# A three-stage fp32 kernel on one core: stores cut by rows, weights split earlier at the stage borders, and another order of the folded matrix work in the attention stage

## The chip, the cores and the metric

The kernel runs on one core of a Trainium2 chip. The metric is the device time of one execution in microseconds; the median of the runs before the change is 2282.91 us.

## What is computed

The reference runs three stages one after the other:

```python
# 1 attention: B, H, S, D = 4, 8, 768, 48, one state [D, D] per batch and head
for t in range(S):
    y[:, :, t] = einsum('bhd,bhde->bhe', q[:, :, t], state)
    v_old = einsum('bhde,bhd->bhe', state, kt)
    state = state + bt * einsum('bhd,bhe->bhde', kt, vt - v_old)
# 2 experts: N, D, E, F = 3072, 384, 8, 1024
P = exp(logits - max); 8 times: rows to sum 1, columns to sum N / E
for e in range(E):
    out += P[:, e:e + 1] * (maximum(x @ w1[e], 0.0) @ w2[e])
# 3 bilinear
h = ((x @ w1) * (x @ w2)) @ w3
return h @ w_out
```

The kernel computes `w3 @ w_out` once (v3o, 1024 x 384) and uses `ab @ v3o` in the third stage. That product is called the fold below.

## The kernel before, in words

**Precision.** Large products run with fp32r operands split in two: `_hi` is the rounded copy that ScalarE (ACT) makes, `_lo` is the rest, made by VectorE (DVE) or GpSimd (POOL). Each product is three matmuls: hi hi, lo hi, hi lo.

**Attention.** The sequence is cut into chunks of 64 tokens, and a body works on GROUP = 2 chunks; there are GROUPS = 6 bodies, all unrolled (`loop`). The 32 heads sit in slots, so each step of TensorE (PE) is a run of many small matmuls (48 to 64 rows, 32 to 64 columns). Body g needs the inverse of a 32 x 32 triangular block per slot, which DVE builds in `invert` one body ahead, in 31 steps of two instructions; between the steps it does the other DVE work of body g at places named in `WHERE` (`update0` is the first update of the state, at step 10 or 8). The chain is: `take_blocks` (DVE, wants the gram matrices copied by ACT), `lengths` (one square root on ACT, L370), `norms` (DVE, from L504), `invert`, `give_blocks`, then on PE `compose` (L728, L731), `read_state`, `write`, `grow` (all at L764), and the update on DVE (L579). For the bodies ahead PE turns k and q (`turn`, L662) and makes their products (`grams`, L676; `products`, L688), each a run of small matmuls. The PSUM banks go round in the order written in `body_steps` and `first_steps`.

**The fold** is cut into 80 units: 16 "turn" units (4 transposes, L702) and 64 "product" units (one 128x128x384 product, L711). `fill(g, place)` on PE and `take(g, place)` on ACT handle the units of one place. 24 units belong to the prologue (8 places), 56 to bodies 0 to 2 (11 places each). Its matrices `v3_sb` and `v_out_sb` are loaded by the queue of SyncE (SP) between k, q and v.

**Experts** (`route`). 6 token tiles of 512 for each of 8 experts. In a tile PE does make(0), make(1), then make(f) and use(f-2) in turn; make(f) is 9 matmuls at L1186, use(f) is 9 at L1200. ACT's `hidden` (L1064) makes `h_hi`, DVE's `low_part` (L1090) makes `h_lo`. In the last tile of an expert ACT and POOL also split the next expert's weights: ACT at L1078 and L1083, POOL at L1032 and L1037. The raw weights come through `stage1` (room for 4 of 8 column blocks) and `stage2` (4 slots). `load(e, half)` on SP waits until POOL has split the 4 blocks that lie in `stage1`, then issues 6 loads (L976), then 4 of `stage2` (L970), in order. ACT is in order too: it waits for `st1_loaded` at block 4 before `hidden` of the next block. The first tile starts behind the softmax: POOL's reduction over partitions, then DVE, then the exponential on ACT (L1067), which stands ahead of the first `hidden`; the rounds of `P` run on DVE between the parts of tiles 0 and 1 (`spread`).

**Bilinear.** 6 tiles again; make(f) is 18 matmuls at L1357, use(f) 12 at L1372. It starts with operands made in its own prologue: `z_hi`, `z_lo` of tile 0 (ACT L1282, DVE L1319) and `u_hi`, `u_lo` from v3o (ACT L1298, DVE L1322; 8 loads of SP at L1248). At a tile's end DVE copies 4 banks to `out_sb` (L1335), and SP stores each with one DMA (L1252).

Of the kernel before, what the change touches and what calls it, by code (L numbers as in the profile page):

```python
# [20 lines left out]
GROUP = 2  # L21
# [34 lines left out]
def attention(nc, q, k, v, beta, v3, v_out, v3o, w_gate, w1, w2, x_hi, x_lo, weights, shares, place):  # L56
# [23 lines left out]
    with ExitStack() as ctx:  # L80
# [103 lines left out]
        first_steps = steps("kt", 0, TURN) + steps("kw", 0, WIDE) + steps("qt", 0, TURN) + steps("qw", 0, WIDE)  # L184
        first_steps += steps("kt", 1, TURN) + steps("kw", 1, WIDE)
# [30 lines left out]
        FOLDS, FOLDS_FIRST, PLACES_FIRST, PLACES = 2 * FC + FC * FC, 24, 8, 11  # L216
# [26 lines left out]
        def _(sp):  # L243
# [70 lines left out]
        def _(act):  # L314
# [83 lines left out]
            def body(g, par, nxt, nxt2):  # L398
                act.wait_ge(inv_ready, 2 * g + 1)
# [3 lines left out]
                take(g, 0)  # L403
# [6 lines left out]
                if nxt:  # L410
                    lengths(g + 1)
                take(g, 1)
# [5 lines left out]
                take(g, 2)  # L418
                written(g, 0)
                high_w(g, (1,))  # L420
                take(g, 3)
# [4 lines left out]
                take(g, 4)  # L426
                take_x(g, 0)
                high_w(g, (3,))
                take(g, 5)
                if nxt2:  # L430
                    wide("kt", g + 2, 0, k_turned[par])
                    wide("kt", g + 2, 1, k_turned[par])
                written(g, 1)
                if nxt2:
                    wide("kt", g + 2, 2, k_turned[par])
                    wide("kt", g + 2, 3, k_turned[par])
                high_w(g, (4,))
                take(g, 6)
                if nxt:
                    wide("qt", g + 1, 0, q_turned)  # L440
                    wide("qt", g + 1, 1, q_turned)
                if nxt2:
                    wide("kw", g + 2, 0, gram[par])
                    wide("kw", g + 2, 1, gram[par])
                take(g, 7)
                read(g, 1)
                if nxt:
                    wide("qt", g + 1, 2, q_turned)
                    wide("qt", g + 1, 3, q_turned)
                if nxt2:  # L450
                    wide("kw", g + 2, 2, gram[par])
                    wide("kw", g + 2, 3, gram[par])
                take(g, 8)
                if nxt:
                    wide("qw", g + 1, 0, gates)
# [3 lines left out]
                take(g, 9)  # L459
                if nxt:  # L460
                    wide("qw", g + 1, 2, gates)
                    wide("qw", g + 1, 3, gates)
                take(g, 10)
# [14 lines left out]
            take(-1, 0)  # L478
            for j in range(WIDE):
                wide("qw", 0, j, gates)  # L480
            take(-1, 1)
            for j in range(TURN):
                wide("kt", 1, j, k_turned[1])
            take(-1, 2)
            for j in range(WIDE):
                wide("kw", 1, j, gram[1])
# [3 lines left out]
            for place in range(3, PLACES_FIRST):  # L490
                take(-1, place)
# [5 lines left out]
        def _(dve):  # L497
# [71 lines left out]
            def body(g, par, nxt, nxt2):  # L569
# [29 lines left out]

                subtract(0, 0)  # L600
# [3 lines left out]
                if nxt:  # L604
                    take_blocks(g + 1, 1 - par)
# [40 lines left out]
        def _(pe):  # L646
# [9 lines left out]
            def turn(kind, g, c, src):  # L656
# [10 lines left out]
            def grams(g, c, par):  # L667
                pe.wait_ge(copied, after("kt", g, QUADS * c + 1))
                out = [bank("kw", g, QUADS * c + b) for b in range(QUADS)]
                for i in range(QP):  # L670
                    for x in range(2):
# [9 lines left out]
            def products(g, c, par):  # L681
                pe.wait_ge(copied, after("qt", g, QUADS * c + 1))
                out = [bank("qw", g, QUADS * c + b) for b in range(QUADS)]
                for i in range(QP):
                    for b in range(QUADS):
# [99 lines left out]
            def read_state(g, c):  # L785
                if GROUP * g + c == 0:
                    pe.wait_ge(copied, after("kw", 1, WIDE - 1))
# [32 lines left out]
            def body(g, par, nxt, nxt2):  # L820
                fill(g, 0)
# [4 lines left out]
                fill(g, 1)  # L826
# [6 lines left out]
                fill(g, 2)  # L833
# [3 lines left out]
                fill(g, 3)  # L837
# [4 lines left out]
                fill(g, 4)  # L842
                residual(g, 1, par)
                turn_x(g, 0)
                fill(g, 5)
                if nxt2:
                    pe.wait_ge(*k_there(g + 2))
                    turn("kt", g + 2, 0, k_rows[(g + 2) % AHEAD])
                write(g, 1)
                if nxt2:  # L850
                    turn("kt", g + 2, 1, k_rows[(g + 2) % AHEAD])
# [568 lines left out]
```

## Time and profile before

| what | value |
|---|---|
| times of 3 runs | 2280.85, 2282.91, 2291.05 us |
| the profiled execution | 2289.58 us, its span 2287.8 us |
| PE busy | 2183.0 us, 95% of the span |
| DVE, ACT, POOL busy | 672.2, 513.2, 386.9 us |
| attention, until PE starts on the experts | 375.5 us |
| experts | from 375.5 to about 1962 us |
| bilinear | to 2268 us, then the last stores |
| granted clock of PE | mean 0.965; 0.83 in attention |

Times are microseconds from the start of the span unless marked ns. PE's busy time counts matmuls whose ends are modelled. Small fp32 matmuls leave two records each: a step of 64 small matmuls shows as x128 in the profile.

### The profile page before, as it was taken

To read this page: it belongs to the slowest core of one execution; us is meant where nothing else is said; L and a number is where in the kernel's file an instruction comes from. 1 tells how busy PE (TensorE), PEld (TensorE's weight loads), DVE (VectorE), ACT (ScalarE), POOL (GpSimd) and SP (SyncE) were. 2 spreads that over 40 slices of the span, in tenths; PEclk is the share of its full clock that TensorE was granted. 3 is DMA by queue.
4 is the path that set the end of the run, shared out by engine and by line. 5 is a ranking of instruction groups with operands and counts; after the bars stand their busy time and mean duration, and the time that the engine had idled before them with its cause. 6 is when DMAs were issued, how large, how long until landed. Compare 5 with 4: busy or idle time off the path is not lost.

```text
span 2287.8 us, 44182 instructions
## 1 busy us (share of the span) xinstructions
PE 2183.0 (95%) x18020; PEld 1813.5 (79%) x18020; DVE 672.2 (29%) x1240; ACT 513.2 (22%) x945; POOL 386.9 (17%) x343
## 2 busy tenths in 40 slices
PE   6888788999999999999999999999999999999996
PEld 5666676887888888888888888888888888788885
DVE  6666673421222222222222222221222122211111
ACT  3444443111211211211121121112112111322221
POOL 0000002001210411221131131112114012422321
PEclk6989878999999999999999999999999999999998
DMA  7122221000100200010020001002002000100000
GB/s 165 40 63 59 52 76 29 20 5 22 52 9 5 64 9 8 22 48 9 5 64 9 9 31 38 9 5 64 9 9 64 5 9 11 49 14 14 15 20 20
DMA packets 112018, 70.39 MB, mean 31 GB/s; under 512 B 80816, under 2 KB 98224, under 8 KB 111920
## 3 DMA queue, kind: packets, MB, share of 16 engines
q1 hardware_dynamic: 109008, 64.09, 10.6%
q10 hardware_dynamic: 2912, 4.82, 0.6%
q8 instruction: 82, 1.34, 0.2%
q14 instruction: 16, 0.13, 0.0%
HBM read 62.50 MB, written 6.39 MB: 30 GB/s over the span
## 4 chain that ended last, share of the span: by engine, by line
PE 77%; DMA 2%; issue 1%; SPq 1%; DVE 1%; ACT 1%; POOL 0%; ACTq 0%; DVEq 0%; POOLq 0%
PE mbank L1186 33%; PE mbank L1200 32%; PE mbank L1357 8%; PE mbank L1372 4%; DMA stage<-in_moe_w_dram 2%; SPq L976 1%; POOL weights L1032 0%; DVE h_lo L1090 0%; ACT h_hi L1064 0%; DVE x_lo L1319 0%; DMA stage<-v3o 0%; ACT weights L1078 0%; ACT x_hi L1298 0%; ACT x_lo L1282 0%; DVE stage L1335 0%
## 5 line engine op out<-in xcount | busy, mean ns | idle before, releaser
L1186 PE MATMUL mbank<-x_hi,weights 128*128 x2304 | 713.1, 391 | 13.8 <-DVE h_lo L1090 12.3
L1200 PE MATMUL mbank<-h_hi,weights 128*128 128x512 f32 x2304 | 710.5, 390 | 0.0
L1090 DVE SCALAR_TENSOR_TENSOR h_lo<-mbank,h_hi 128x512 fp32r<-128x512 f32 x384 | 265.6, 692 | 973.9 <-ACT h_hi L1064 973.8
L1186 PEld LDWEIGHTS mbank<-x_hi,weights 128*128 128x128 f32 x2304 | 433.2, 188 | 107.0 <-DVE h_lo L1090 12.1
L1200 PEld LDWEIGHTS mbank<-h_hi,weights 128*128 128x128 f32 x2304 | 433.3, 188 | 90.3
L1064 ACT ACTIVATE h_hi<-mbank 128x512 fp32r<-128x512 f32 x384 | 229.5, 598 | 1202.7 <-PE mbank L1186 1202.7
L1186 PE MATMUL mbank<-x_lo,weights 128*128 x1152 | 449.6, 390 | 0.0
L1200 PE MATMUL mbank<-h_lo,weights 128*128 128x512 f32 x1152 | 448.4, 389 | 0.0
L1028 POOL TENSOR_TENSOR acc<-acc,scaled 128x512 f32 (+1 forms) x126 | 160.2, 1300 | 1009.2 <-DVE scaled L1107 1009.2
L1186 PEld LDWEIGHTS mbank<-x_lo,weights 128*128 128x128 f32 x1152 | 217.0, 188 | 45.3
L1200 PEld LDWEIGHTS mbank<-h_lo,weights 128*128 128x128 f32 x1152 | 216.5, 188 | 45.0
L1357 PE MATMUL mbank<-x_lo,weights 128*128 128x512 f32 x864 | 206.8, 395 | 4.4 <-DVE x_lo L1319 4.2
L1357 PEld LDWEIGHTS mbank<-x_lo,weights 128*128 128x128 f32 x864 | 163.1, 190 | 39.2 <-DVE x_lo L1319 5.8
L1107 DVE TENSOR_TENSOR scaled<-mbank,p_wide 128x512 f32<-128x512 f32 x126 | 79.3, 685 | 205.7 <-PE mbank L1200 205.7
L1032 POOL TENSOR_TENSOR weights<-stage,weights 128x384 fp32r<-128x384 f32 x64 | 64.6, 1015 | 238.9 <-issue 130.6
L1372 PE MATMUL mbank<-x_hi,h_hi 128*128 128x384 f32 x384 | 98.0, 336 | 0.0
L1266 POOL TENSOR_TENSOR h_lo<-scaled,h_hi 128x512 fp32r<-128x512 f32 x48 | 62.1, 1293 | 208.5 <-ACT h_hi L1291 208.5
L1330 DVE TENSOR_TENSOR scaled<-mbank,p_wide 128x512 f32<-128x512 f32 x48 | 33.2, 692 | 216.1 <-PE mbank L1357 212.8
L296 POOL TENSOR_TENSOR weights<-w_raw,weights 128x768 fp32r<-128x768 f32 (+1 forms) x7 | 15.1, 2164 | 354.9 <-ACT weights L366 354.9
L1372 PEld LDWEIGHTS mbank<-x_hi,h_hi 128*128 128x128 f32 x384 | 70.3, 188 | 2.8
L1037 POOL TENSOR_TENSOR weights<-stage,weights 128x384 fp32r<-128x384 f32 x64 | 64.4, 1017 | 9.3 <-ACT weights L1083 9.3
L555 DVE TENSOR_TENSOR prod<-l_prob,d_prob 128x31 f32<-128x31 f32 (+15 forms) x186 | 63.8, 343 | 6.4
(129 smaller groups left out, 1257.2 us busy)
## 6 DMA issues: line engine op xcount, KB each, us to landing
stage<-in_moe_w_dram SPq DMA_DIRECT2D x64, 192.0 KB, 6.5
p_wide<-p_rows SPq DMA_DIRECT2D x48, 256.0 KB, 3.2
stage<-in_moe_w_dram SPq DMA_DIRECT2D x84, 128.0 KB
k_rows<-in_k_dram SPq DMA_DIRECT2D x48, 96.0 KB, 3.1
q_rows<-in_q_dram SPq DMA_DIRECT2D x48, 96.0 KB
v_raw<-in_v_dram SPq DMA_DIRECT2D x48, 96.0 KB, 3.2
out_dram<-stage SPq DMA_DIRECT2D x24, 192.0 KB
v_sb<-in_moe_w_dram ACTq DMA_DIRECT2D x6, 512.0 KB, 3.8
```

The source lines that it names most:

```text
L555: ins = dve.tensor_tensor(part, l_prob[:, j + 1:, j].unsqueeze(2).to_broadcast(shape), d_prob[:, j, 0:j + 1].unsqueeze(1).to_broadcast(sha ...
L1028: pool.tensor_tensor(tile, tile, scaled[:, k], ALU.add).then_inc(added, 1)
L1032: pool.tensor_tensor(w1_lo[:, :, f], stage1[:, :, f % RING], w1_hi[:, :, f].bitcast(F32), ALU.subtract).then_inc(low1, 1)
L1037: pool.tensor_tensor(w2_lo[:, f], stage2[:, f % RING], w2_hi[:, f].bitcast(F32), ALU.subtract).then_inc(low2, 1)
L1064: act.activation(h_hi[:, f % RING], banks[f % 2][:], ACT.Relu).then_inc(high_h, 1)
L1090: dve.scalar_tensor_tensor(h_lo[:, f % RING], banks[f % 2][:], 0.0, h_hi[:, f % RING].bitcast(F32), ALU.max, ALU.subtract).then_inc(low_h, 1)
L1107: dve.tensor_tensor(scaled[:, k], banks[2 + K * s + k][:], p_wide[:, s], ALU.mult).then_inc(scaled_ready, 1)
L1186: mm = pe.matmul(banks[f % 2][:], w[:, k, f], x[:, tile], start=first, stop=(k == K - 1 and x is x_lo))
L1200: mm = pe.matmul(banks[2 + K * s + k][:], w[:, f, cols], h[:, f % RING], start=(f == 0 and w is w2_hi and h is h_hi), stop=(f == FC - 1 an ...
L1266: pool.tensor_tensor(h_lo[:, f % RING], ab_sb[:, f % 2], h_hi[:, f % RING].bitcast(F32), ALU.subtract).then_inc(ab_low, 1)
L1357: mm = pe.matmul(bank[:], block, z[:, s, k], start=first, stop=(k == K - 1 and z is z_lo))
L1372: mm = pe.matmul(banks[4 + u][:, 0:DM], h[:, f % RING, cols], w[:, f], start=(f == 0 and h is h_hi and w is u_hi), stop=(f == FC - 1 and h ...
```

## The change

It has seven edits:

1. *Stores by rows*: each output DMA of 128 partitions becomes two of 64; the destination of one is then 64 rows of one batch instead of 2 batches of 64 rows. DVE copies the first three banks at a tile's end as soon as each is summed.
2. *Weights in pairs*: `stage1` is filled in pairs of column blocks (12 loads of half the size, each 6 waiting for 2 split blocks) instead of fours.
3. *First tile*: ACT and DVE do the first two blocks of tile 0 ahead of the exponential; the rounds of `P` start two blocks later.
4. *Last tile*: v3o is loaded in one DMA two tiles before the end of the experts, and ACT and DVE make `u_hi`, `u_lo`, `z_hi`, `z_lo` inside the last tile.
5. *Prologue of attention*: `kt 1` and `kw 1` come ahead of `qw 0`; all 24 prologue units of the fold come after them in one piece; the loads of `v3_sb` and `v_out_sb` wait for `kw 0` and go behind k of group 1.
6. *Bodies*: 14 places instead of 11; 8 of them lie in the middle of `turn`, `grams` or `products`. No place lies ahead of `compose` any more.
7. *Square root first*: `lengths(g + 1)` opens ACT's body, and `take_blocks(g + 1)` opens DVE's.

```diff
-        first_steps = steps("kt", 0, TURN) + ... + steps("qt", 0, TURN) + steps("qw", 0, WIDE)
-        first_steps += steps("kt", 1, TURN) + steps("kw", 1, WIDE)
+        first_steps = steps("kt", 0, TURN) + ... + steps("qt", 0, TURN)
+        first_steps += steps("kt", 1, TURN) + steps("kw", 1, WIDE) + steps("qw", 0, WIDE)
-        FOLDS, FOLDS_FIRST, PLACES_FIRST, PLACES = 2 * FC + FC * FC, 24, 8, 11
+        FOLDS, FOLDS_FIRST, PLACES_FIRST, PLACES = 2 * FC + FC * FC, 24, 1, 14
...
             load(q_in, 0, q_rows, q_loaded)
+            load_k(1)
+            sp.wait_ge(made, after("kw", 0, WIDE - 1))
             sp.dma_start(v3_sb[:, 0], v3_in[0]).then_inc(v3_loaded[0], 16)
             sp.dma_start(v_out_sb[:], ...).then_inc(vo_loaded, 16)
-            load_k(1)
             sp.dma_start(v3_sb[:, 1], v3_in[1]).then_inc(v3_loaded[1], 16)
...
             def body(g, par, nxt, nxt2):          # ACT
+                if nxt:
+                    lengths(g + 1)
                 act.wait_ge(inv_ready, 2 * g + 1)
...
             def body(g, par, nxt, nxt2):          # DVE
+                if nxt:
+                    take_blocks(g + 1, 1 - par)
                 subtract(0, 0)
                 subtract(0, 1)
...
-            def grams(g, c, par):
+            def grams(g, c, par, beside=None):
                 for i in range(QP):
+                    if i == QP // 2 and beside:
+                        fill(*beside)
...
             def body(g, par, nxt, nxt2):          # PE
-                fill(g, 0)
                 pe.wait_ge(inv_ready, 2 * g + 2)
                 compose(g, 0, par)
                 compose(g, 1, par)
                 read_state(g, 0)
-                fill(g, 1)
+                fill(g, 0)
...
-                    turn("qt", g + 1, 0, q_rows)
+                    turn("qt", g + 1, 0, q_rows, (g, 7))
                 if nxt2:
-                    grams(g + 2, 0, par)
-                fill(g, 7)
+                    grams(g + 2, 0, par, (g, 8))
...
+        def load_pair(e, p):
+            sp.wait_ge(low1, FC * e + 2 * p - 2 + RING + FC)
+            cols, slots = slice(2 * p * 128, (2 * p + 2) * 128), slice(2 * (p % 2), 2 * (p % 2) + 2)
+            for k, rows, src in feature_rows(w1[e + 1][:, cols]):
+                sp.dma_start(stage1[rows, k, slots].rearrange(...), src).then_inc(st1_loaded[p % 2], 16)
         def load(e, half):
-            sp.wait_ge(low1, FC * e + RING * half + RING + FC)
-            ...
+            for p in range(2):
+                load_pair(e, 2 * half + p)
...
         load_shares(E - 1)
+        sp.wait_ge(g1_done, FC * (TILES * E - 2))
+        sp.dma_start(u_lo[:].bitcast(F32), v3o_rows.rearrange("f p n -> p f n")).then_inc(u_loaded, 16)
         load_last(1)
...
+        for f in range(FC):                       # ACT, tile 0
+            if f == LAG:
+                act.wait_ge(top_minus, 1)
+                act.activation(shares[:], shares[:], ACT.Exp, bias=sums[:, 2, 0:1]).then_inc(exp_ready, 1)
+            hidden(0, f)
+        def bilinear_first(f):                    # ACT, beside the last tile
+            if f == 0:
+                act.wait_ge(added, K * TILES * (E - 1) + K + K)
+                act.wait_ge(g1_done, FC * (TILES * E - 1))
+                for k in range(K):
+                    act.copy(z_hi[:, 0, k], ac[:, k, 0:T]).then_inc(z_high, 1)
+            elif f <= FC:
+                act.wait_ge(u_loaded, 16)
+                act.copy(u_hi[:, f - 1], u_lo[:, f - 1].bitcast(F32)).then_inc(u_high, 1)
+        for f in range(FC):                       # DVE, last tile
+            low_part(TILES * E - 1, f)
+            if f == 0:
+                ... z_lo of the 3 blocks of tile 0
+            else:
+                lower_u(f - 1)
...
-                sp.dma_start(out_rows[g, u // 2, 2 * (u % 2):2 * (u % 2) + 2], out_sb[:, u]).then_inc(out_stored, 16)
+                for i, half in enumerate(HEADS):
+                    sp.dma_start(out_rows[g, u // 2, 2 * (u % 2) + i], out_sb[half, u]).then_inc(out_stored, 16)
...
-            dve.wait_ge(used, FC * g + FC + RING)
             for u in range(SUB):
+                if u < SUB - 1:
+                    dve.wait_ge(summed, (SUB - 1) * g + u + 1)
+                else:
+                    dve.wait_ge(used, FC * g + FC + RING)
                 dve.tensor_copy(out_sb[:, u], banks[4 + u][:, 0:DM]).then_inc(out_ready, 1)
```

## Rows read from the trace of the kernel before

**Rows 1.** Chain that ended last, pieces that open a tile: start, us, what

```profile
415.04 6.12 PE mbank L1186 x27
...
545.60 6.13 PE mbank L1186 x27
...
582.74 6.12 PE mbank L1186 x27
...
1929.28 6.12 PE mbank L1186 x27
...
2019.80 12.28 PE mbank L1357 x54
...
2069.48 12.28 PE mbank L1357 x54
```

**Rows 2.** Waits of PE behind 380 us: us in total, times, longest us

```profile
PE mbank L1186 <- DVE h_lo L1090: 12.3, 8, 3.1
```

**Rows 3.** Attention bodies 0 to 2: busy of PE, PEld, DVE, ACT, POOL; PEclk, DMA share

```profile
66.70:123.00 56.30, 48.34 (x1623) 37.74 (x1622) 39.28 (x91) 24.84 (x50) 0.00 (x0) 0.91 0.22 50
123.00:184.90 61.90, 54.13 (x1636) 42.33 (x1635) 39.52 (x91) 26.25 (x53) 0.00 (x0) 0.83 0.27 58
184.90:238.90 54.00, 46.35 (x1626) 36.10 (x1625) 39.31 (x91) 23.48 (x49) 0.00 (x0) 1.00 0.28 57
```

**Rows 4.** Waits of PE in attention, the longest group

```profile
PE bank L676 <- issue: 17.2, 8, 5.3
```

**Rows 5.** Timeline where the experts start

```profile
375.48 1.15 PE L1186 MATMUL mbank<-x_hi,weights 128*128 x2 [1.51 <-DVEq L1139]
...
384.57 0.72 PE L1186 MATMUL mbank<-x_hi,weights 128*128 x2 [3.12 <-DVE h_lo L1090]
```

**Rows 6.** Groups of the page: busy us, mean ns of one, idle before

```profile
L1090 DVE SCALAR_TENSOR_TENSOR h_lo<-mbank,h_hi 128x512 fp32r<-128x512 f32 x384 | 265.6, 692 | 973.9 <-ACT h_hi L1064 973.8
...
L1064 ACT ACTIVATE h_hi<-mbank 128x512 fp32r<-128x512 f32 x384 | 229.5, 598 | 1202.7 <-PE mbank L1186 1202.7
```

**Rows 7.** Timelines of SP and ACT at the border of experts 2 and 3

```profile
955.99 4.46 SPq L976 DMA_DIRECT2D stage<-in_moe_w_dram  x6
...
966.83 0.51 ACT L1078 CAST weights<-stage 128x384 fp32r<-128x384 f32 x1 [8.46 <-DMA stage<-in_moe_w_dram]
```

**Rows 8.** Window at that border

```profile
960.00:961.00 1.00, 1.00 (x7) 0.81 (x6) 0.00 (x0) 0.00 (x0) 0.00 (x0) 1.00 0.26 96
```

**Rows 9.** Timeline of DVE where the bilinear stage starts

```profile
1963.86 4.85 DVE L1319 TENSOR_TENSOR x_lo<-acc,x_lo 128x512 fp32r<-128x512 f32 x3
```

**Rows 10.** Timeline of the end, a window of it, and DMA issues of the page

```profile
2269.06 7.50 SPq L1252 DMA_DIRECT2D out_dram<-stage  x4
...
2270.00:2280.00 10.00, 0.00 (x0) 0.00 (x0) 0.29 (x1) 0.00 (x0) 0.00 (x0) 0.67 0.13 44
...
v3o<-v3o_sb ACTq DMA_DIRECT2D x8, 192.0 KB, 2.2
```

**Rows 11.** Timeline of PE in the prologue, and the first compose

```profile
21.68 0.90 PE L676 MATMUL bank<-k_turned 48*32 48x64 f32 x40 [5.32 <-issue]
...
49.36 1.32 PE L676 MATMUL bank<-k_turned 48*32 48x64 f32 x71 [4.18 <-issue]
...
66.68 2.21 PE L728 MATMUL bank<-d_turned,gram 32*32 32x32 f32 x128
```

**Rows 12.** DMA queues of the page: packets, MB, share of 16 engines

```profile
q8 instruction: 82, 1.34, 0.2%
```

**Rows 13.** Waits of DVE in attention

```profile
DVE norm L504 <- ACT norm L370: 33.7, 6, 9.7
DVE state L579 <- PE bank L764: 22.8, 4, 16.5
```

**Rows 14.** Timelines of DVE (first update of body 4) and PE (compose of body 5)

```profile
307.87 1.02 DVE L579 TENSOR_TENSOR state<-state,bank 112x384 f32<-112x384 f32 x2 [1.14 <-PE bank L764]
...
335.39 3.63 PE L728 MATMUL bank<-d_turned,gram 32*32 32x32 f32 x128 [2.80 <-DVE d_blocks L564]
```

More of the change, by code:

```diff
@@ L477, in _ @@
                 wide("qt", 0, j, q_turned)
-            take(-1, 0)
+            for j in range(TURN):
+                wide("kt", 1, j, k_turned[1])
+            for j in range(WIDE):
+                wide("kw", 1, j, gram[1])
             for j in range(WIDE):
                 wide("qw", 0, j, gates)
[L481 to L486, printed above, removed]
+            take(-1, 0)
             act.wait_ge(gate_zero, 2)
@@ L889, in _ @@
                 turn("qt", 0, c, q_rows)
-            fill(-1, 0)
-            for c in range(GROUP):
-                products(0, c, 0)
-            fill(-1, 1)
+            residual(0, 0, 0)
             pe.wait_ge(*k_there(1))
@@ L896, in _ @@
                 turn("kt", 1, c, k_rows[1])
-            fill(-1, 2)
             for c in range(GROUP):
                 grams(1, c, 1)
-            residual(0, 0, 0)
-            for place in range(3, PLACES_FIRST):
-                fill(-1, place)
+            for c in range(GROUP):
+                products(0, c, 0)
+            fill(-1, 0)
             loop(body)
@@ L954, in route @@
     waited = sem("waited")
-    st1_loaded = sem("st1_loaded")
+    st1_loaded = [sem(f"st1_loaded{i}") for i in range(2)]
     st2_loaded = [sem(f"st2_loaded{i}") for i in range(RING)]
@@ L1141, in _ @@
         dve.sem_inc(added, K)
+        for f in range(LAG):
+            low_part(0, f)
         dve.wait_ge(top_all, 1)
@@ L1165, in _ @@
             tiles(0, g2, True)
-        with dve.Fori(1, E) as e:
+        with dve.Fori(1, E - 1) as e:
             with dve.Fori(0, TILES // 2) as g2:
                 tiles(e, g2)
+        with dve.Fori(0, TILES // 2 - 1) as g2:
+            tiles(E - 1, g2)
+        for f in range(FC):
+            low_part(TILES * E - 2, f)
+        scale(E - 1, TILES // 2 - 1, 0)
+        for f in range(FC):
+            low_part(TILES * E - 1, f)
+            if f == 0:
+                for k in range(K):
+                    dve.wait_ge(z_high, k + 1)
+                    dve.tensor_tensor(z_lo[:, 0, k], ac[:, k, 0:T], z_hi[:, 0, k].bitcast(F32), ALU.subtract).then_inc(z_low, 1)
+            else:
+                lower_u(f - 1)
+        lower_u(FC - 1)
+        scale(E - 1, TILES // 2 - 1, 1)
     @block.tensor
@@ L1209, in _, with bilinear_operands @@
                             use(f - LAG)
-    return low1, low2, g1_done, g2_done, low_h, scaled_ready, added
-def bilinear(nc, ctx, block, sb_all, route_sems, v3o_rows, out_rows):
-    x_hi, x_lo, acc, w1_hi, w1_lo, w2_hi, w2_lo, stage1, stage2, p_wide, scaled, banks, h_hi, h_lo = sb_all
-    ac = acc.rearrange("q (k n) -> q k n", k=K)
+    return low1, low2, g1_done, g2_done, low_h, scaled_ready, added, u_low, z_high, z_low
+def bilinear_operands(x_hi, x_lo):
     u_hi = x_hi[:, 0:FC * DM].rearrange("q (f n) -> q f n", f=FC)
@@ L1222, in bilinear @@
     z_lo = x_lo[:, 2 * K * T:4 * K * T].rearrange("q (s k t) -> q s k t", s=2, k=K)
+    return u_hi, u_lo, z_hi, z_lo
+def bilinear(nc, ctx, block, sb_all, route_sems, out_rows):
+    x_hi, x_lo, acc, w1_hi, w1_lo, w2_hi, w2_lo, stage1, stage2, p_wide, scaled, banks, h_hi, h_lo = sb_all
+    ac = acc.rearrange("q (k n) -> q k n", k=K)
+    u_hi, u_lo, z_hi, z_lo = bilinear_operands(x_hi, x_lo)
     a_sb = p_wide
```

170 lines of the change are left out of this document (85 added, 85 removed).

## The prediction

> **What bounds the kernel now.** I read the page first, then the chain that ended last, then the waits of PE, then timelines and windows where one of them points to a place. PE is busy for 95% of the span, so only the time in which it stands or runs at the low clock can be won. In the chain the experts' tiles open 32.64 us apart ((545.60 - 415.04) / 4 [rows 1]): that is 144 matmuls of 227 ns with no gap. So the experts lose time at their borders alone, and there the waits of PE name one cause, `h_lo`, 8 times, 12.3 us in all [rows 2]. The bilinear stage runs in the same way with a period of 49.68 us [rows 1]. Attention is another matter: three bodies take 54 to 62 us each for the same work [rows 3], and PE stands mostly for "issue" [rows 4], that is for its own instructions. I therefore add up five borders and then attention.
>
> **First tile (edit 3).** Tile 1 opens at 415.04, so tile 0 should have begun at 382.40; PE began it at 375.48 [rows 1, 5]: 6.9 us are lost. The first 18 matmuls ran until 381.45 (384.57 less its wait of 3.12 [rows 5]), 5.97 us instead of 18 x 0.227 = 4.08; those 1.9 us stay. The other 5.0 are the wait for `h_lo` behind the reduction and the exponential, and the slow matmuls after it. With blocks 0 and 1 ahead of the exponential, `h_lo` 0 is there 0.6 + 0.7 us [rows 6] after make(0), near 380.3, before PE wants it. Block 2 is wanted 8 us later, which covers the exponential. The shares are then ready some 3 us later than now at worst; their cover is tile 1. Gain 5.0, bounds 3.1 (the clock stays low all the same) and 5.0.
>
> **Weights in pairs (edit 2).** From tile 5's opening (545.60) to tile 6's (582.74) is 37.14 us, 4.5 too many; from 582.74 to 1929.28 are 41 tiles, 1346.54 us for 1338.24, 8.3 too many over six borders [rows 1]. At one of them SP issues the six loads at 955.99 and ACT, standing since 958.37, goes on at 966.83 [rows 7]; behind it in its queue stand `hidden` of the next blocks, and for these DVE and PE wait. The first pair of the second half waits for block 1 instead of block 3, which is 27 matmuls or 6.1 us earlier. Its loads have half the size: 384 KB at the 96 GB/s of that stretch [rows 8] are 4.0 us, and six issues take 4.5 [rows 7], so it lands about 6.5 us after the first issue, near 956.4, before ACT asks. The second pair goes at 955.99 and lands by 962.5; ACT asks for it near 966. The loads of `stage2` stand behind the same twelve issues and start within 0.5 us of where they do now, and ACT, free earlier, asks for the first of them near 970. Gain 4.5 + 8.3 = 12.8; bounds 8 (some borders keep a wait of 1 us at the half-size loads) and 12.8.
>
> The DMA share of 0.26 is 4.2 of 16 engines [rows 8]. The Trainium skill (DMA: Bandwidth & Descriptors, on why a DMA increments its semaphore by 16) says that a DMA uses the largest number of engines up to 16 that divides the slowest dimension on both sides. That dimension is 4 here, so by the rule the halves stay on 4 engines and don't hasten; the trace agrees for before. If they did spread to 16 the term would still be 12.8.
>
> **Last border (edit 4).** Backwards from 2019.80 by 49.68, bilinear tile 0 would open at 1970.12; tile 47 opens at 1929.28 and could end at 1961.92 [rows 1]. So 8.2 us are lost to `z_lo`, then the loads of v3o. The new place costs something: DVE makes three `z_lo` in the last tile ahead of `h_lo` 1. Beside POOL's adds they took 4.85 us for three [rows 9]; started 4.1 us into the tile they end at 9.0, `h_lo` 1 at 9.7, and PE wants it at 8.2 (36 matmuls): a wait of 1.5. At 0.69 each, as DVE's other 512-column work [rows 6], there is none. I take 0.75. The 1536 KB of v3o now load two tiles early in an idle queue. The `u` parts add 0.5 us a block to ACT and DVE, which have 4.08. PE then enters new code with no wait to hide its instructions: nothing, or up to 5.3 us [rows 11]; I take 1.0, nearer nothing because the code follows in order. Gain 6.5, bounds 1.4 and 8.2.
>
> **Stores (edit 1).** After the last matmul SP issues four stores from 2269.06, and the span ends at 2287.8; the DMA share there is 0.13, 2.1 engines, at 44 GB/s [rows 10]. Stores of v3o, with 128 rows of the same 1536 bytes, land 2.2 us after issue [rows 10]. So the two engines are the limit, not the copies. After: the first bank is copied about 1.5 us sooner, eight issues of 0.74 us [rows 7] run from 2267.6 to 2273.5, the last lands 1.7 us behind its issue's end, and the end is near 2275.5. Gain 12.3; bounds 9 (landing twice as slow) and 13.5. In the five other tiles the stores lie behind 49 us of matmuls.
>
> The same rule of the skill gives 2 engines for the old store (slowest dimension 2) and 16 for each new one (64); the trace agrees with the 2. By its fixed cost of about 2 us for a DMA (same page) the end would be the same within 0.5 us.
>
> The borders come to 5.0 + 12.8 + 6.5 + 12.3 = 36.6.
>
> **Prologue of attention (edit 5).** PE waits 5.32 us at 16.4, until 21.68, while 2 MB of `v_sb` and `v_out_sb` load, and 4.18 until 49.36 [rows 11]. Instructions come in 82 transfers of 16 KB [rows 12], and the waits lie about 128 small matmuls apart, so PE waits for such transfers, and they queue with the other loads. The moved loads free the first wait: it becomes about 2 us, so PE is 3.4 us earlier. But they now fall on the products of `kt 1`, `kw 1` and `qw 0`, some 5.5 transfers, which had folds among them to cover a slow transfer and now have none: I take 4.7 us each, 18.3 + 26 = 44.3, then 1.5 for the last products, then the folds. Thirteen product and three turn units now take 12.7 us ahead of `compose`, part of it at the low clock; for all 24 I take 18.5. Compose at 64.3 against 66.68 [rows 11]: gain 2.4. Bounds: 3.7 us a transfer gives 8; 7.4 (5.32 + 2.1 of work, the slowest seen [rows 11]) gives a loss of 12. DVE's first inverse is ready near 53, so it doesn't set this.
>
> **Bodies 0 to 2 (edit 6).** They take 56.3, 61.9 and 54.0 us [rows 3] with the same 56 units to do. Body 2 ran at the full clock and was busy 46.35, body 1 at 0.83 and 54.13. If a transfer of instructions needs about 3.7 us and 128 small matmuls only 1.5 to 2.2 us, then 13 transfers are 48 us, and a body of 46 us of work could take 48 to 50 if the large matmuls lay evenly among the small. The new places do half of that: they break the runs of `turn`, `grams` and `products`, not `compose`, `write` or `read_state`. I take 10 us over the three bodies: body 1 coming down to body 2's level gives 7.9 and body 0 2.3, or as much from fewer waits at a lower clock. Bounds 0 and 22 (50 us each).
>
> **Square root first (edit 7).** DVE waits 33.7 us for it in six bodies [rows 13], but that isn't on the path. In bodies 0 to 3 PE is behind DVE. In body 4 DVE is the path, and there its first update waits for PE at 307.87 [rows 14]; an earlier start of the inverse ends in that same wait, which only grows. From 307.87 to `compose` at 335.39 [rows 14] nothing changes. So I cost it at nothing; its cover is that wait. The bound for a loss: ACT's in-order queue now waits for `take_blocks`, 1.9 us, ahead of the scaled inverse, four times, 8 us, if DVE were late. `take_blocks` itself moves into a wait for PE.
>
> **Sum.** 36.6 + 2.4 + 10 = 49.0. The profiled execution took 2289.58 (span 2287.8), so its like would take 2240.6; it lies 6.7 above the median of the runs, 2282.91, which gives 2233.9. I predict 2234.
>
> **Rivals.**
> (a) *Attention gives nothing*: PE's instruction memory holds enough ahead, and moving folds changes little. The Trainium skill (Advanced Engine Details and Errata, ISA cache) gives lines of 16 KB and 128 KB for TensorE, which would be eight lines. A wait of 4.18 us at 49.36, after 20 us in which PE used only some 4 transfers [rows 11], speaks against a store that deep. Gain 36.6 to 39: 2244 to 2246. Chance 0.22.
> (b) *Attention gives more*: bodies of 50 us, 22 instead of 10: 2222. For it speaks the even spread, against it the untouched runs. Chance 0.13.
> (c) *The prologue starves*: 7.4 us for each transfer, a loss of 12 instead of a gain of 2.4: 2248. Chance 0.10.
> (d) *The borders don't do what they should*: ACT still stands at the pairs and DVE at `z_lo`, half of 19.3 lost: 2244. Chance 0.05.
> (e) *Slower*: ACT's wait for `take_blocks` at the head of a body puts DVE's inverse of body g + 1 in series with PE's work of body g. It must cost 49 + 11.4 = 60 us, 12 in each of five bodies, to end at over 2294; DVE's work there is 1.9 us. Chance 0.02.
> My forecast: 0.48, its own range 2224 to 2242. The range 2219 to 2252 leaves out the far ends of (b) and (c).
>
> 0.5%, 11.4 us, is about what this measurement can tell from no change. Faster by more needs under 2271.5: 0.95. Within: 0.03. Slower: 0.02.
>
> **What would show it.** Right: no wait of PE for `h_lo` behind tile 0; expert tiles 32.64 us apart across every border; DMA share of the last stores near 1 and a span end 7 to 8 us behind the last matmul; `compose` of body 0 at 62 to 67; bodies 0 to 2 shorter, bodies 3 to 5 as before. Wrong: new "issue" waits between 20 and 45 us, or PE standing for DVE at block 3 of tile 47.

## The result, and the profile after

The changed kernel takes 2253.40 us (median of 4 runs, 2248.06 to 2259.03) against 2286.98 us before: ratio 0.9855, interval [0.9818, 0.9893], some 33 us faster. I forecast 2234 with a range of 2219 to 2252. The sign was right; the time lies 19 us above the forecast and 1.4 us above the range. The profiled executions differ by 30.6 us (2289.58 and 2259.03). Of all the runs below one is left out, a run of the 13th kernel in a slow state (2741.58 us, at a mean granted clock of 0.739).

The page of the changed kernel, top of its parts 1 and 2:

```profile
span 2257.2 us, 44424 instructions
PE 2185.2 (97%) x18020; PEld 1819.5 (81%) x18020; DVE 673.6 (30%) x1240; ACT 513.5 (23%) x945; POOL 389.6 (17%) x343
PEclk6889877999999999999999999999999999999999
```

The same 18020 matmuls; PE's share of the span rose from 95% to 97%, because the span shrank around them. The chain across the first tiles and the first border, and all that PE waited for behind 380 us:

```profile
382.54 8.00 PE mbank L1248 x27
417.06 6.12 PE mbank L1248 x27
547.62 6.12 PE mbank L1248 x27
580.26 6.12 PE mbank L1248 x27
612.90 6.12 PE mbank L1248 x27
```

```profile
PE mbank L1248 <- DVEq L1184: 1.4, 1, 1.4
PE bank L767 <- ACT logit_t L354: 0.8, 1, 0.8
PE mbank L1248 <- DVE h_lo L1131: 0.7, 1, 0.7
PE mbank L1410 <- DVEq L1370: 0.3, 1, 0.3
```

Before, these waits held 12.3 us for `h_lo` [rows 2], and the first border's tile lasted 37.14 us [rows 1]. Now 547.62, 580.26 and 612.90 are 32.64 apart, and 2.1 us are left of the 13.8 that `make` (L1186 before, L1248 now) stood. From the experts' start (382.54) to tile 1 (417.06) are 34.52 us, where before 375.48 to 415.04 were 39.56 [rows 1, 5]: the first tile gained 5.0. But tile 1 opens 2 us later than before, so attention is 7.1 us longer. Where the bilinear stage starts, and at the end (timelines of PE and SP, a window behind SP's first issue with busy PE, PEld, DVE, ACT, POOL, PEclk, DMA share and GB/s, and the stores in the page):

```profile
1952.44 12.54 PE L1410 MATMUL mbank<-x_lo,weights 128*128 128x512 f32 x54 [0.35 <-DVEq L1370]
2250.45 0.34 PE L1425 MATMUL mbank<-x_hi,h_lo 128*128 128x384 f32 x1
```

```profile
2249.99 5.25 SPq L1312 DMA_DIRECT2D out_dram<-stage  x8
```

```profile
2249.99:2257.20 7.21, 0.80 (x5) 0.48 (x3) 1.40 (x3) 0.00 (x0) 0.00 (x0) 0.72 0.46 109
```

```profile
out_dram<-stage SPq DMA_DIRECT2D x48, 96.0 KB, 2.1
```

With no gap tile 47 would end at 417.06 + 47 x 32.64 = 1951.14, and the bilinear stage starts 1.3 us later. The last matmul ends at 2250.79, the span 6.4 us behind it; before it was 19.6 us (2268.2 to 2287.8). The eight stores are issued in 5.25 us, and the window has a DMA share of 0.46 and 109 GB/s, against 0.13 and 44 [rows 10]; from 2251 to 2256 it is 0.60 and 142 GB/s.

Attention by stages. Windows of bodies 0, 1 and 2 of the changed kernel, from compose to compose, same columns:

```profile
64.21:124.91 60.70, 53.28 (x1620) 40.82 (x1620) 43.31 (x96) 24.56 (x51) 0.00 (x0) 0.83 0.26 58
124.91:183.86 58.95, 51.34 (x1636) 40.03 (x1637) 39.49 (x91) 25.29 (x52) 0.00 (x0) 0.91 0.23 51
183.86:244.64 60.78, 53.20 (x1632) 40.74 (x1632) 39.43 (x91) 25.08 (x52) 0.00 (x0) 0.92 0.27 54
```

They take 180.4 us, where [rows 3] sum to 172.2. The compose of body 0 comes at 64.21 (66.68 before [rows 11]); from body 3's compose (244.64) to the experts' start are 137.9 us against 136.6. So attention is -2.5 + 8.2 + 1.3 = +7.1 us. The larger waits of PE in bodies 0 to 2:

```profile
PE bank L681 <- ACT q_turned L318: 7.8, 6, 1.5
PE bank L735 <- ACT gates L318: 2.8, 3, 1.0
PE bank L735 <- issue: 2.5, 1, 2.5
PE bank L771 <- issue: 1.9, 2, 1.4
PE bank L738 <- ACT gd L381: 1.8, 1, 1.8
PE bank L681 <- issue: 1.7, 2, 1.0
```

The issue waits did fall, from 13.1 to 9.0 us in all. Two waits are new: `compose` (L735) stands for the copies of `gates`, as no fold lies between products and compose any more, and L738 for `gd`. And PE is busy for 157.8 us instead of 148.8 with the same products.

### The profile page after: what moved, and what is told of

The parts are those of the page before. It is cut to its first block, busy times and chain, and to the rows that moved or that the text cites. A ratio compares the mean times of both kernels' runs of the same rounds, so it can differ in the third digit from the quotient of the medians.

```text
span 2257.2 us, 44424 instructions
## 1 busy us (share of the span) xinstructions
PE 2185.2 (97%) x18020; PEld 1819.5 (81%) x18020; DVE 673.6 (30%) x1240; ACT 513.5 (23%) x945; POOL 389.6 (17%) x343
## 4 chain that ended last, share of the span: by engine, by line
PE 82%; DVE 0%; issue 0%; ACT 0%; DVEq 0%; ACTq 0%
PE mbank L1248 35%; PE mbank L1262 35%; PE mbank L1410 9%; PE mbank L1425 4%; DVE x_lo L1226 0%; DVE h_lo L1131 0%; DVE stage L1388 0%; ACT x_lo L1119 0%; ACT weights L1079 0%; DVE scaled L1148 0%; DVE sums L1183 0%; DVEq L1147 0%; ACT h_hi L1074 0%; ACTq L1073 0%
## 5 line engine op out<-in xcount | busy, mean ns | idle before, releaser
L1248 PE MATMUL mbank<-x_hi,weights 128*128 x2304 | 710.8, 390 | 2.1 <-DVEq L1184 1.4
L1248 PEld LDWEIGHTS mbank<-x_hi,weights 128*128 128x128 f32 x2304 | 433.0, 188 | 92.8 <-issue 1.5
L1248 PE MATMUL mbank<-x_lo,weights 128*128 x1152 | 448.6, 389 | 0.0
L1248 PEld LDWEIGHTS mbank<-x_lo,weights 128*128 128x128 f32 x1152 | 216.7, 188 | 44.9
L1042 POOL TENSOR_TENSOR weights<-stage,weights 128x384 fp32r<-128x384 f32 x64 | 65.8, 1035 | 211.3 <-issue 122.2
L1326 POOL TENSOR_TENSOR h_lo<-scaled,h_hi 128x512 fp32r<-128x512 f32 x48 | 62.1, 1294 | 209.0 <-ACT h_hi L1351 209.0
```

The lines of the kernel that those rows point to most:

```text
L1042: pool.tensor_tensor(w1_lo[:, :, f], stage1[:, :, f % RING], w1_hi[:, :, f].bitcast(F32), ALU.subtract).then_inc(low1, 1)
L1248: mm = pe.matmul(banks[f % 2][:], w[:, k, f], x[:, tile], start=first, stop=(k == K - 1 and x is x_lo))
L1326: pool.tensor_tensor(h_lo[:, f % RING], ab_sb[:, f % 2], h_hi[:, f % RING].bitcast(F32), ALU.subtract).then_inc(ab_low, 1)
```

## The experiments

All times are medians beside runs of the kernel before on the same chip, whose medians were 2285.5 to 2288.1. "Lost clock" is the mean over a kernel's runs of time x (1 - mean granted clock). "Changes" counts how often PE goes from products on a part of the array (64 rows or fewer) to full-width ones in bodies 0 to 2, by the order of its instructions. All kernels but the first row's and 2 have the borders' edits.

| kernel | us (runs) | ratio, interval | lost clock | changes |
|---|---|---|---|---|
| before | 2286.9 (49) | | 75.5 | 36 |
| changed kernel | 2253.4 (4) | 0.9855 [0.9818, 0.9893] | 67.1 | 48 |
| 1 borders alone | 2249.3 (5) | 0.983 [0.9809, 0.985] | 63.9 | 36 |
| 2 attention alone | 2295.9 (12) | 1.0037 [1.0023, 1.0051] | 85.3 | 48 |
| 3 borders + prologue | 2250.2 (5) | 0.9829 [0.9805, 0.9853] | 64.8 | 36 |
| 4 changed, root as before | 2258.9 (6) | 0.986 [0.9836, 0.9884] | 69.2 | 48 |
| 5 changed, runs uncut | 2257.7 (6) | 0.9875 [0.9846, 0.9904] | 75.3 | 45 |
| 6 borders, 6 lumps | 2261.6 (6) | 0.9898 [0.9871, 0.9925] | 75.0 | 24 |
| 7 changed, last lump as cover | 2254.6 (5) | 0.9858 [0.9827, 0.9888] | 65.8 | 48 |
| 8 changed, finer | 2259.7 (5) | 0.9882 [0.9853, 0.9911] | 76.4 | 56 |
| 11 borders, two lumps moved | 2254.4 (5) | 0.9852 [0.983, 0.9875] | 71.2 | 36 |
| 12 the same + root first | 2249.2 (5) | 0.9833 [0.9814, 0.9852] | 63.9 | 36 |
| 13 borders + places alone | 2260.5 (5) | 0.989 [0.9864, 0.9915] | 71.9 | 48 |
| 14 all but the places | 2250.7 (5) | 0.9853 [0.983, 0.9876] | 67.1 | 36 |
| 15 the same, 7 lumps | 2258.7 (6) | 0.9881 [0.9861, 0.9902] | 73.8 | 27 |

**Where the loss is (1 to 4).** Kernel 1 is the kernel before with edits 1 to 4, kernel 2 with edits 5 to 7. Kernel 3 adds edit 5 to kernel 1 (the new order of the prologue in all engines), with the 11 places of a body:

```
-        FOLDS, FOLDS_FIRST, PLACES_FIRST, PLACES = 2 * FC + FC * FC, 24, 8, 11
+        FOLDS, FOLDS_FIRST, PLACES_FIRST, PLACES = 2 * FC + FC * FC, 24, 1, 11
```

Kernel 4 takes edit 7 out of the changed kernel (`lengths` and `take_blocks` back at their old places).

> The kernel before with the edits at the experts' borders and stores alone (first tile, weights in pairs, last border, stores); attention untouched. Theory A (the trace of after read piece by piece: first tile 5.0, pairs 12.8, last border 6.6, stores 13.2 = 37.6 us gained, and attention 7 us longer): 2287 - 37.6 = 2249 us (2246 to 2253), so as fast as the changed kernel or faster. Rival B (attention did gain its 12 us in most executions and the profiled one is an odd one, the borders giving only some 21 to 25): 2262 to 2266.

> The kernel before with the attention edits alone (new order of the prologue, folding inside the runs of small products, blocks and root first in a body). Theory A: 2287 + 4 to 7 = 2291 to 2294 us, slower than before. Rival B: 2275, faster by the 12 us of the forecast.

> Borders and the new prologue (its order, its transfers, its 24 folds in one lump), the bodies with their old 11 places of folding and old heads. Theory A with the loss in the bodies: 2249 - 2.4 = 2247 (2243 to 2250), the compose of body 0 at about 64.3. Rival C (the loss comes from the new prologue, the bodies only show it, since transfers or copies run later against PE): 2253 to 2257.

> The changed kernel with the root of the gates and the copying of the blocks back at their old places in a body (ScalarE and VectorE alone differ). Theory A with folding inside the small runs as the cause: 2253 as the changed kernel, within 3. Rival D (root and blocks first delay the t and gd copies on ScalarE, and PE with them; seen as the new 1.77 us wait for gd in body 0): 2245 to 2249.

Kernel 1 came out as theory A had it, 2249.3, and kernel 2 at 2295.9, 2 us above its theory A: the borders give 37.6 us, and attention as a whole loses 9 us when it is changed alone. Rival B fell. Kernel 3 shows the new prologue at no difference (2250.2 against 2249.3; 2247 was expected). Kernel 4 was no faster than the changed kernel, so rival D fell; at 2258.9 it was 3 us slower than its own theory allowed. Bodies 0 to 2 of kernel 1, which have the old places, sum to 171.4 us:

```profile
64.30:119.50 55.20, 47.10 (x1627) 36.70 (x1627) 39.37 (x91) 24.81 (x50) 0.00 (x0) 0.94 0.23 53
119.50:179.60 60.10, 51.36 (x1638) 39.96 (x1637) 39.56 (x91) 26.11 (x53) 0.00 (x0) 0.89 0.26 57
179.60:235.70 56.10, 47.99 (x1629) 36.98 (x1629) 39.38 (x91) 23.40 (x49) 0.00 (x0) 0.97 0.31 62
```

**How many lumps, and where (5 to 8).** Kernel 5 puts each fold ahead of a run instead of into it:

```
-                    if i == QP // 2 and beside:
+                    if i == 0 and beside:
```

(in `grams` ahead of its wait). Kernel 6 is kernel 1 with `i // 2 * 2` for `i` in `folds`, so that every other place is empty. Kernel 7 moves the last lump:

```
-                    products(g + 1, 1, 1 - par, (g, 13))
+                    products(g + 1, 1, 1 - par)
+                fill(g, 13)
```

Kernel 8 has 28 half places and drops the two halves in at `i in (3, 5)`. ScalarE's order follows in each.

> The changed kernel with each fold that it drops into the middle of a run of small products put ahead of that run instead: the same 14 places and the same folds, but no run is cut. Theory S (each cut costs TensorE about 0.3 us, since bodies 0 to 2 of the three kernels with cut runs show 156 to 159 us of TensorE busy against 146 to 149 in the three with whole runs): 8 cuts x 3 bodies x 0.3 = 7 us less busy, about 2247 (2245 to 2250). Rival F (the busy time grew with the lower clock, not with the cuts): 2253, unchanged.

> The borders' edits with the old attention, but its folds in 6 lumps per body instead of 11 (whole runs as before). Theory S: 5 fewer changes between folds and small products, 15 in all at 0.2 to 0.3 us each (a lump of two products takes 0.84 us, one of four 1.49: 0.325 each and 0.19 over) = 3 to 5 us less busy: 2249 - 4 = 2245 if the fetch waits stay. Rival I (lumps exist to hide fetches of instructions: with fewer of them the issue waits, 14.9 us in bodies 0 to 2, rise by more): 2252 to 2256.

> The changed kernel with the last fold of a body put behind the last products instead of into them, so that TensorE has work while ScalarE copies the gates ahead of the compose. Expected by the trace: the three waits for gates (1.04, 0.76 and 1.03 us) go, with three cuts: 2253 - 3 to 4 = 2249.5. Rival: the lump delays the compose by as much as it hides: 2253.

> The changed kernel with the folds of each run of small products dropped in at two points of it instead of one (22 pieces a body instead of 14, the folds' number unchanged). Theory S: 8 more cuts x 3 bodies x 0.3 = 7 us more busy, less 1 to 3 us of fetch waits: 2258 (2256 to 2261). Rival F (cuts are free, the clock does it): 2250 to 2254; and by the reason behind the change, more fetches hidden, below 2253.

The finer kernel came out as expected (2259.7), the other three didn't: leaving the runs whole at 14 places gained nothing (5), the cover took the gates' waits away but no time that can be told (7), and fewer lumps cost 12 us (6, even more than its rival said). So cutting a run in its middle is not the cause, and the number of lumps has an optimum between. Bodies 0 to 2 of kernel 8, and then of kernel 6:

```profile
64.90:125.60 60.70, 52.50 (x1621) 38.77 (x1621) 43.42 (x96) 24.73 (x51) 0.00 (x0) 0.89 0.27 60
125.60:182.30 56.70, 50.97 (x1637) 39.57 (x1638) 39.48 (x91) 25.19 (x52) 0.00 (x0) 0.94 0.23 50
182.30:251.20 68.90, 63.03 (x1633) 45.75 (x1634) 39.63 (x91) 25.14 (x52) 0.00 (x0) 0.78 0.30 59
```

```profile
63.20:125.90 62.70, 49.07 (x1625) 38.00 (x1624) 39.25 (x91) 27.39 (x53) 0.00 (x0) 0.89 0.24 55
125.90:190.90 65.00, 55.05 (x1632) 44.84 (x1631) 38.80 (x91) 23.71 (x50) 0.00 (x0) 0.76 0.26 56
190.90:245.50 54.60, 48.46 (x1632) 38.77 (x1631) 40.14 (x92) 23.77 (x50) 0.00 (x0) 0.94 0.26 53
```

Both have a body at 0.76 to 0.78 of the clock. The finer one has the least issue waits of all (6.1 us), and PE is busy for 166.5 us in it. The coarse one has 16.2 us of issue waits and 152.6 busy, where kernel 1 has 14.9 and 146.4: the reason that its rival gave, more issue waits, explains 1.3 us of the profile's 11. Its lost clock is 11 us above kernel 1's; what takes the clock down there is open.

**The price of a change, by itself (9, 10).** Behind attention, in kernel 1, a loop of six rounds, whose results nobody reads:

```
+            with pe.Fori(0, 6) as r:
+                for part in range(8):
+                    small(part)
+                    wide_pair(part)
```

Kernel 10 is this; kernel 9 has all eight `small` ahead of all eight `wide_pair`.

> A measurement by itself, on the kernel of the first run: behind attention's last product TensorE runs a loop of 6 rounds, each with 256 small products (64x48, the turning of k) and then 16 wide ones (128x384, as the folds), whose results nobody reads. Expected from rows of before at full clock (32 small ones 0.48 us, a wide one 0.325): 8 x 0.48 + 16 x 0.325 = 9.0 us a round, 54 in all, beside e10. Both theories.

> The same loop with the same products in another order: 8 times 32 small ones and 2 wide ones a round, so 7 more changes each way a round, 42 in all. Theory S (a change to wide products and back costs the weight load of the first wide one, 0.19 us, to the 0.33 that the finer kernel suggests): 8 to 14 us longer than the grouped loop. Rival F (changes are free, only the clock differs): within 2 us of it.

A row counts a product of this type twice, so x64 below are the 32 small ones and x4 the two wide ones; the expectation had missed that, and a round takes twice what it said. First the grouped loop's rows, then the alternating one's:

```profile
382.55 3.34 PE L913 MATMUL bank<-ident,k_rows 64*48 64x64 f32 x222 [0.35 <-ACT shares L357]
387.07 2.00 PE L913 MATMUL bank<-ident,k_rows 64*48 64x64 f32 x128 [1.18 <-issue]
390.54 2.00 PE L913 MATMUL bank<-ident,k_rows 64*48 64x64 f32 x128 [1.47 <-issue]
394.28 0.76 PE L913 MATMUL bank<-ident,k_rows 64*48 64x64 f32 x34 [1.74 <-issue]
394.97 10.59 PE L918 MATMUL bank<-k_rows,ident 128*128 128x384 f32 x32
405.49 7.36 PE L913 MATMUL bank<-ident,k_rows 64*48 64x64 f32 x512
412.78 7.68 PE L918 MATMUL bank<-k_rows,ident 128*128 128x384 f32 x23
```

```profile
379.11 1.11 PE L913 MATMUL bank<-ident,k_rows 64*48 64x64 f32 x64 [0.35 <-ACT shares L357]
380.15 1.56 PE L918 MATMUL bank<-k_rows,ident 128*128 128x384 f32 x4
381.64 1.11 PE L913 MATMUL bank<-ident,k_rows 64*48 64x64 f32 x64
382.68 1.56 PE L918 MATMUL bank<-k_rows,ident 128*128 128x384 f32 x4
```

A grouped round takes 10.52 + 7.29 = 17.81 us, eight alternating parts 8 x 2.53 = 20.24. The seven more changes there and back cost 2.43 us, 0.35 each. Rival F fell: changes are not free. All six rounds of either loop have these lengths, but for the waits below. Each kernel ran once, 2370.8 and 2376.7 us: 5.9 us apart where the loops are 10.2 apart, mostly as the alternating one's attention ended 3.4 us earlier in its profile; the price rests on the rows and not on the two times.

The same rows show the other side. In its first round the grouped loop stood three times, 4.4 us, each 128 products of its listing after the last, and not once in the five rounds behind it. The queue of kind "instruction" moved three transfers of 16 KB in that stretch (382.5 to 394.3), four in the first round of the alternating loop and none in its later ones (so at least four transfers' worth of code stays in store, which speaks for rival (a)'s deep store and doesn't touch code that runs once). So these issue waits are for instructions, and one comes every 3.5 to 3.7 us, near the prediction's 3.7; the alternating loop never stands, as its wide products give the transfers time. The Trainium skill (TensorEngine Tiling (Array Packing), Key Properties) states that changing the tiling mode, and not just the tile, drains TensorE. The 0.35 us are in line with that, but don't show a drain: the first wide product's weight load, 0.19 us, is a part of it that these loops can't tell apart. The Trainium skill (Advanced Engine Details and Errata, ISA Cache) states that a line of 16 KB holds 256 instructions; the spacing of 128 matmuls with their 128 weight loads agrees.

**Two tries, and the places alone (11 to 15).** Kernel 11 is kernel 1 with the lumps 7 and 8 ahead of the grams:

```
+                fill(g, 7)
                 if nxt2:
                     grams(g + 2, 0, par)
-                fill(g, 7)
```

Kernel 12 adds edit 7, kernel 14 edit 5 on top. Kernel 15 is kernel 14 with folds at places 2, 4, 5, 7, 8, 9 and 10 only. Kernel 13 is kernel 1 with edit 6 alone.

> Borders' edits and the old attention, with two of the 11 lumps of folds per body moved from behind the grams to ahead of them. The grams of the old attention wait six times 1.25 us for ScalarE's copies of q in bodies 0 to 2, 7.4 us in all; in the uncut kernel, where a fold stands ahead of the grams, it is 1.9. Number of lumps, cuts and order of small products unchanged. Expected: 5 us less waiting, 2244 (2242 to 2248). Rival: the waits come back as issue waits, since the fetch of the grams' instructions had them as cover: 2249.

> The kernel of the previous run with the root of the gates and the copying of the blocks first in a body, as in the changed kernel. With them at their old places the state's product waited 1.8 us for VectorE once in bodies 0 to 2 (3.1 us in the fourth run), with them first it did not, but the composed products waited 1.8 us for ScalarE once in body 0: no difference to the previous run within 2 us. Rival: root and blocks first gain what the fourth run seemed to lose, 3 to 5 us.

> The borders' edits and, of the attention edits, the places of folding alone: 14 a body, in the middle of the runs of small products, none between the products and the compose; prologue and heads of the bodies as before. Theory S (the loss sits in the places: 12 more changes from small to wide products in bodies 0 to 2 at 0.30 us, 2.8 us of waits for gates, and a lower clock): 2254 to 2258 against 2249. Rival (the parts are harmless one by one, and only with the new prologue do they lose): 2249.

> Borders, new prologue, root and blocks first, and the two lumps ahead of the grams, but 11 lumps a body between whole runs: all of the change but its places of folding. Theory S: 2249 as borders alone (2246 to 2251). Rival: 2253 and more, if prologue and heads together cost what the changed kernel lost.

> The previous kernel with the folds in 7 lumps a body instead of 11: those that stand beside other full-width products, those ahead of the grams and those around the compose; 27 changes from small to wide products in bodies 0 to 2 instead of 36. Theory S: 9 x 0.30 = 2.7 us less, 2246.5, if waits for instructions and the clock stay. Rival (as with the 6 lumps of the sixth run, 24 changes and 2261.6 us: longer stretches of small products lose more in clock and waits than the changes give back): 2255 to 2262.

Kernel 11: the waits for `q_turned` fell from 7.4 to 0.4 us, and bodies 0 to 2 took 172.9 us, no less than kernel 1's 171.4. Its rival was right that nothing is won, but only 2.3 us came back as issue waits (14.9 to 17.2); 5.1 came back as a busier PE (146.4 to 151.5) at a lower clock, by one profile of each. Kernel 12 came out at its rival (5 us faster than 11). Kernel 13 settles the place of the loss: the new places of folding alone are 11.2 us slower than kernel 1 (2260.5 against 2249.3), more than expected, and 9.8 slower than kernel 14, which has all but them (2250.7, as expected). Kernel 15 repeats kernel 6: nine changes fewer and 8 us slower, its rival. Bodies 0 to 2 of kernel 13, and then of kernel 14:

```profile
66.23:124.17 57.94, 48.00 (x1619) 36.86 (x1619) 38.92 (x91) 24.77 (x50) 0.00 (x0) 0.94 0.25 56
124.17:184.49 60.32, 53.37 (x1636) 41.61 (x1636) 40.02 (x92) 25.55 (x52) 0.00 (x0) 0.89 0.30 62
184.49:246.28 61.79, 55.19 (x1632) 42.12 (x1633) 39.42 (x91) 25.22 (x52) 0.00 (x0) 0.86 0.22 45
```

```profile
62.13:118.37 56.24, 48.19 (x1623) 37.83 (x1622) 43.35 (x96) 25.22 (x51) 0.00 (x0) 0.94 0.26 58
118.37:181.10 62.73, 53.26 (x1636) 41.86 (x1636) 40.47 (x95) 26.38 (x53) 0.00 (x0) 0.86 0.29 61
181.10:236.03 54.93, 48.09 (x1626) 37.48 (x1625) 38.55 (x87) 23.45 (x48) 0.00 (x0) 0.94 0.25 51
```

The five kernels with the borders' edits and the old 11 lumps (1, 3, 11, 12, 14) have medians of 2249.2 to 2254.4, on average 2250.8; the five with 14 new places (changed, 4, 5, 7, 13) 2253.4 to 2260.5, on average 2257.0. By the means of their 25 and 26 runs the new places cost 5.9 us, give or take 2.4 (two standard errors); kernel 13's 11 is the upper end. The lowest, kernels 1 and 12, are 4 us under the changed kernel, within the two intervals' overlap.

The profiles say in what the loss lies. In the eight that have the old lumps (before, 1, 3, 9 to 12, 14) bodies 0 to 2 take 171.4 to 178.4 us, and PE is busy for 146.4 to 151.7 of them; in the six that have the new places (changed, 2, 4, 5, 7, 13) they take 176.6 to 181.4, and PE is busy for 155.5 to 158.8. The rest, in which PE stands, is 21 to 27 us in the old ones and 20 to 26 in the new. So with the new places the same products take some 8 us longer, partly at a lower clock, and PE stands 2 us less.

## Why the prediction missed

**The starting point.** 4.1 of the 19 us are none of the steps': I took 2282.91 us, the median of three runs, as the level of the kernel before, and with the fourth run it is 2286.98 (2286.9 over 49). The gain was forecast at 49.0 us and measured at 33.6, 15.4 too little. That the time lies outside the range by as little as 1.4 us is chance; that bodies 0 to 2 went the other way is not.

**Right, by their own steps.** The four borders were forecast at 36.6 us and gave 37.6 by kernel 1's median. By the profile: first tile 5.0 (5.0 forecast). Pairs 12.8 (12.8): every border reads 32.64, and at the border of experts 2 and 3 SP's loads start 7.1 us into the tile (946.36 less 939.30), where they started at 12.5 (955.99 less 943.46): 5.5 us earlier, 6.1 forecast. Last border: of the 8.2 us lost 1.3 are left, 6.9 gained (6.5); PE stands 0.67 us for `h_lo` 8.2 us into tile 47, where I had taken 0.75. Stores 13.2 (12.3). By the rule that I cited there (the Trainium skill, DMA: Bandwidth & Descriptors, on why a DMA increments its semaphore by 16) a new store may use 16 engines and the old one 2. The trace agrees as far as the share of 0.46 is 7.4 engines, 9.6 between 2251 and 2256, where it was 2.1; the share near 1 that I had named as a sign didn't come, and the gain didn't need it. Less lost clock is in these terms: it is 63.9 us in kernel 1, where before it was 75.5.

**Wrong: "Bodies 0 to 2 (edit 6) ... I take 10 us".** The bounds were 0 and 22, a gain or nothing; in the profile the three bodies are 8.2 us longer, and edit 6 costs 5.9 us over the ten kernels, 11.2 in kernel 13. The step counted what PE stands or loses in clock and held the products' own time fixed, and just that time grew (157.8 us busy for 148.8), while all standing fell by no more than 1 us. Three things failed in it.
- The cure was taken for free. Twelve more changes between small and full-width products are 12 x 0.35 = 4.2 us. It is an estimate, from the loops' kinds of products and the full clock. I read what a lump hides and not what it costs, though the rows were in the trace of before (timeline of PE): a lump of two fold products took 1.49 us from start to start, one took 0.84, which is 0.65 for a product and 0.19 on top.

```profile
70.82 1.56 PE L711 MATMUL bank<-v_out_sb,v_turned 128*128 128x384 f32 x4
72.31 2.21 PE L731 MATMUL bank<-gd,d_blocks 32*32 32x32 f32 x128
...
78.03 0.91 PE L711 MATMUL bank<-v_out_sb,v_turned 128*128 128x384 f32 x2
78.87 0.94 PE L764 MATMUL bank<-delta,k_rows 64*48 64x48 f32 x64
```

- The cover that was moved away was not priced. Without the fold between products and compose PE stands 2.8 us for `gates` (kernel 13 too). The 1.8 us for `gd` need edit 7 too: kernels 4 and 13, without it, have none, but stand 3.1 and 3.3 us for DVE's `state` instead.
- The fetch waits were taken as removable. They went from 13.1 to 9.0 us in the profiles, 4.1 less, and the waits for ScalarE took that up. Kernel 11 is of the same kind: a wait for ScalarE of 7 us taken away, and no time won.

**The clock.** I read body 1's 0.83 against body 2's 1.00 [rows 3] as something that places could change for the better. Over 129 runs of fifteen kernels (all in the table), each compared with the mean of its own kernel, a run with 1 us more of lost clock is 0.57 us longer. By that, 4.6 of kernel 13's 11 us (71.9 against 63.9) and 5.6 of kernel 2's 9 (85.3 against 75.5) go with the clock. In the ten kernels the new places lose 4.0 us more of clock, give or take 3.2, which would be 2.3 of the 5.9 us; that leaves 3.6, near the 4.2 of the changes. So two parts of the loss have a size, and this split is an estimate. Kernel 2 shows that the edits of attention come with less clock; for the places alone single kernels overlap (65.8 in 7, 71.2 in 11). Why less clock is granted is open. Kernels with fewer changes (6, 15) lose it too, and one execution differs from the next: body 2 of the changed kernel drops where before it didn't, behind an issue wait of 1.36 us at 187.85, and the same kernel's runs spread over 11 us.

**Wrong: prologue, "gain 2.4".** The 2.4 us stand in the two traces (66.68 and 64.21), but kernel 1 with the old prologue has its first compose at 64.27, and kernels 1 and 3 don't differ. The wait of 5.32 us fell to 2.58, but the sign that I had named for being wrong came too: behind it PE stands for "issue" for 3.05, 0.70, 1.55 and 1.28 us between 26 and 42 us, and all such waits ahead of the first compose are 12.1 us, where they were 12.8. Over the profiles the old prologue gives 63.2 to 66.7, the new one 62.1 to 68.0. The starting point of my step was one draw out of this spread.

**Square root first, "at nothing".** Kernels 12 against 11 and the changed kernel against 4 both say 5 us faster by medians, 4.0 and 3.4 by means, with run-to-run spreads of 4 to 14 us; in lost clock 12 and 11 differ by 7.3 us, which would be 4.2. DVE's wait for the root fell (33.7 us [rows 13] to 8.1), and its waits for PE at `delta` and the update of the state grew, as the step had it (L573 and L579 together from 46.3 to 56.8). Whether the 5 us are real stays open.

**The rivals.** None had attention's places as a loss. Rival (a) was nearest in kind, 2244 to 2246, but not by its reason alone: the places did change something; rival (c) had the right size, 12 us, in the wrong place. The slower case needed 60 us of one mechanism and was rightly small. The sum redone: 37.6 for the borders, 0 for the prologue, 0 to 5 for the root and -5.9 for the places is 32 to 37 (26 to 31 with kernel 13's -11.2); the medians differ by 33.6, the profiles by 30.6.

## What to carry to other kernels

A stall that repeats with one named releaser and a fixed period on either side can be summed and won in full; waits for instructions and a low clock in unrolled code are not a sum to be won, since a wait taken away comes back as another. Before work is strewn among small products as cover, price each change of tile size there and back, and what the work covered at its old place. Put the engine's busy time beside its waits: here the waits fell and the busy time grew by more. Where one profiled body differs from its twins by 10 us, look at several executions before calling the best of them reachable.

## What the runs showed of the hardware

- A change from small products (tiles of 64*48) to full-width ones (128*128, 384 columns) and back costs 0.35 us at the full clock (17.81 against 20.24 us for the same products, kernels 9 and 10).
- Small products in code that runs for the first time stand for their instructions, 1.2 to 1.7 us every 128 of the listing, with one transfer of 16 KB on the instruction queue each time and the other DMA queues idle; two full-width ones per 32 small hide this wholly (kernels 9 and 10).
- In a stretch at the low of the two clocks, 1.2 GHz, 64 listed small products take 3.65 us, where they take 2.07 at 2.4 GHz (the product of `state` and `q_turned` in the kernel before, at 127.06 and 68.82).
